# A compact state, a shorter inverse norm, a new order of engine programs and a moved weight load in a three-stage kernel

## What was changed

- The state `st` and its update `stn` hold 48 instead of 96 columns per pair of heads; the mask `own` and the zeros are gone. `ks`, `state` and `out_state` make one product per head instead of one per pair.
- The inverse norm takes four operations of VectorE instead of six; a small bias in ScalarE's square root takes the place of the clamp.
- TensorE, VectorE, ScalarE and GpSimd go through the parts of a step in another order.
- In the expert stage SyncE issues the third expert's load after it has signalled experts 0 and 1.

```diff
-        kst = sb("kst", [128, 2, G * PAIRS, 2, HALF])
+        kst = sb("kst", [128, 2, G * H, D])
-        st = sb("st", [128, 2, G * PAIRS, 2, HALF])
-        stn = sb("stn", [128, G * PAIRS, 2 * D])
+        st = sb("st", [128, 2, G * PAIRS, D])
+        stn = sb("stn", [128, G * PAIRS, D])
...
 # ScalarE, roots
-                nc.scalar.activation(nrm[:, 1, :], nrm[:, 0, :], ACT.Sqrt).then_inc(root_done, 1)
+                nc.scalar.activation(nrm[:, 1, :], nrm[:, 0, :], ACT.Sqrt, bias=tiny[:, 0:1], scale=0.25).then_inc(root_done, 1)
...
 # ScalarE, order
-            kT_copy(0, 0)
             for t in range(-1, NS + 2):
-                kT_copy(t + 1, 1)
+                pt_copy(t - 1, 6)
+                kT_copy(t + 1, 0)
                 p_copy(t, 1)
                 x0_copy(t - 1)
+                kT_copy(t + 1, 1)
...
 # VectorE, inverse_norms
-                nc.vector.tensor_scalar(nrm[:, 2, :], nrm[:, 1, :], 1e-30, None, ALU.max).then_inc(newton, 1)
-                nc.vector.reciprocal(inv, nrm[:, 2, :]).then_inc(newton, 1)
-                nc.vector.tensor_tensor(inv, inv, nrm[:, 0, :], ALU.mult).then_inc(newton, 1)
-                nc.vector.tensor_tensor(inv, inv, nrm[:, 2, :], ALU.add).then_inc(newton, 1)
-                nc.vector.tensor_scalar(nrm[:, 2, :], inv, 0.5, 1e-6, ALU.mult, ALU.add).then_inc(newton, 1)
+                nc.vector.reciprocal(inv, nrm[:, 1, :]).then_inc(newton, 1)
+                nc.vector.scalar_tensor_tensor(inv, nrm[:, 0, :], 0.25, inv, ALU.mult, ALU.mult).then_inc(newton, 1)
+                nc.vector.scalar_tensor_tensor(nrm[:, 2, :], inv, 1e-6, nrm[:, 1, :], ALU.add, ALU.add).then_inc(newton, 1)
                 nc.vector.reciprocal(inv, nrm[:, 2, :]).then_inc(norm_done, 1)
...
 # VectorE, state
-                    nc.vector.tensor_tensor(heads(stn, g, PAIRS), bank[:, 6 + g, 0:DM].rearrange("p (a e) -> p a e", a=PAIRS),
-                                            wide(own, PAIRS), ALU.mult).then_inc(stn_out, 1)
+                    nc.vector.tensor_copy(heads(stn, g, PAIRS), bank[:, 6 + g, 0:PAIRS * D].rearrange("p (a d) -> p a d", a=PAIRS)).then_inc(stn_out, 1)
...
 # VectorE, order
             for t in range(-1, NS + 2):
+                r0(t - 1)
                 merge(t, 1)
-                gram(t + 1, 0)
+                norms(t + 2)
                 merge(t, 2)
                 resid(t - 1)
+                gram(t + 1, 0)
+                solved(t - 1)
                 merge(t, 3)
                 gram(t + 1, 1)
-                solved(t - 1)
-                norms(t + 2)
+                state(t - 1)
+                gram(t + 1, 2)
                 merge(t, 4)
-                gram(t + 1, 2)
+                gram(t + 1, 3)
                 base(t + 1, 0)
-                state(t - 1)
-                gram(t + 1, 3)
                 merge(t, 5)
                 inverse_norms(t + 2)
                 base(t + 1, 1)
                 merge(t, 6)
-                r0(t)
...
 # TensorE, ks
-                    for a in range(PAIRS):
-                        last = mm(bank[:, 6 + g, 96 * a:96 * a + 96], kqT[:, u, PAIRS * g + a, 1, :], st[:, u, PAIRS * g + a, :, 0:D], start=True, stop=True)
-                    last.then_inc(ks_ready, 1)
+                for turn in range(2):
+                    if turn:
+                        pe.wait_ge(ks_half, s + 1)
                     for a in range(PAIRS):
+                        for g in range(G):
+                            hh = g ^ turn
+                            h, rows = 2 * a + hh, slice(HALF * hh, HALF * hh + D)
+                            last = mm(bank[:, 6 + g, D * h:D * h + D], kqT[rows, u, PAIRS * g + a, 1, :], st[rows, u, PAIRS * g + a, :], start=True, stop=True)
+                            if a == PAIRS - 1 and turn:
+                                last.then_inc(ks_ready, 1)
+                    if not turn:
+                        last.then_inc(ks_half, 1)
...
 # TensorE, state and out_state
-                        last = mm(bank[:, 6 + g, 96 * a:96 * a + 96], kst[:, s % 2, PAIRS * g + a].rearrange("p h d -> p (h d)"),
-                                  x1[:, DM * g + 96 * a:DM * g + 96 * a + 96], start=True, stop=True)
+                        for hh in range(2):
+                            h = 2 * a + hh
+                            last = mm(bank[HALF * hh:HALF * hh + D, 6 + g, D * a:D * a + D], kst[:, s % 2, H * g + h, :],
+                                      x1[:, DM * g + D * h:DM * g + D * h + D], start=True, stop=True)
...
-                    mm(bank[:, 6 + g, C * a:C * a + C], st[:, s % 2, PAIRS * g + a].rearrange("p h d -> p (h d)"), qT[:, PAIRS * g + a, :],
-                       start=a == 0, stop=False, skip_group_check=True)
+                    for hh in range(2):
+                        rows = slice(HALF * hh, HALF * hh + D)
+                        mm(bank[rows, 6 + g, C * a:C * a + C], st[rows, s % 2, PAIRS * g + a, :], qT[rows, PAIRS * g + a, :],
+                           start=a == 0, stop=False, skip_group_check=True)
...
 # TensorE, the new order of a step
             for t in range(0, NS + 2):
                 ax(t - 1)
                 gram(t + 1, 0)
                 merge_p(t, 2)
                 apply_inverse(t - 1, r1h, r1h_out, x1_ready)
                 merge_y(t, 3)
                 gram(t + 1, 1)
                 state(t - 1)
                 merge_p(t, 3)
                 gram(t + 1, 2)
                 merge_y(t, 4)
                 out_state(t - 1, 0)
                 gram(t + 1, 3)
                 merge_p(t, 4)
                 out(t - 1, 0)
                 merge_y(t, 5)
                 base(t + 1, 0)
                 out_state(t - 1, 1)
                 merge_p(t, 5)
                 out(t - 1, 1)
                 merge_y(t, 6)
                 base(t + 1, 1)
                 ks(t)
                 merge_p(t, 6)
                 merge_y(t + 1, 1)
                 kT(t + 2, 0)
                 merge_p(t + 1, 1)
                 apply_inverse(t, r0h, r0h_out, x0_ready)
                 kT(t + 2, 1)
                 merge_y(t + 1, 2)
...
 # experts, SyncE
             for e in range(BUFS - 1):
                 load(e)
-            sp.wait_ge(gathered, 16)
-            load(BUFS - 1)
             for e in range(NE):
+                if e == BUFS - 1:
+                    sp.wait_ge(gathered, 16)
+                    load(e)
                 if e == BUFS:
                     sp.wait_ge(routed, 1)
```

More of the change, by code:

```diff
@@ L60, in attention @@
     ALU, ACT, AX = mybir.AluOpType, mybir.ActivationFunctionType, mybir.AxisListType
-    ident, own = cf[:, 0:128], cf[:, 512:608]
+    ident = cf[:, 0:128]
     with ExitStack() as ctx:
@@ L77, in attention @@
         kb = sb("kb", [128, G * PAIRS, 2, HALF])
-        kst = sb("kst", [128, 2, G * PAIRS, 2, HALF])
+        kst = sb("kst", [128, 2, G * H, D])
         spare = sb("spare_a", [128, G * H])
+        tiny = sb("tiny", [128, 1])
         bv = sb("bv", [128, G * DM])
@@ L107, in attention @@
             sem(n) for n in ("ah_done", "al_done", "base_done", "baseT_ready", "baseT_out"))
-        pool_set_up, low_set_up, high_set_up = sem("pool_set_up"), sem("low_set_up"), sem("high_set_up")
+        pool_set_up, low_set_up, high_set_up, tiny_set_up = sem("pool_set_up"), sem("low_set_up"), sem("high_set_up"), sem("tiny_set_up")
         y_ready, yh_out, p_ready, p_out, pt_ready, pt_out = (sem(n) for n in ("y_ready", "yh_out", "p_ready", "p_out", "pt_ready", "pt_out"))
-        ks_ready, r0s_out, r0h_out = (sem(n) for n in ("ks_ready", "r0s_out", "r0h_out"))
+        ks_half, ks_ready, r0s_out, r0h_out = (sem(n) for n in ("ks_half", "ks_ready", "r0s_out", "r0h_out"))
         x0_ready, x0_out, ax_ready, r1h_out = (sem(n) for n in ("x0_ready", "x0_out", "ax_ready", "r1h_out"))
@@ L146, in held @@
         def held(s, g):
-            return heads(st[:, s % 2], g, PAIRS)[:, :, :, 0:D]
+            return heads(st[:, s % 2], g, PAIRS)
         block = ctx.enter_context(nc.Block())
@@ L230, in normalised @@
             def normalised(s, dst):
-                return nc.gpsimd.tensor_tensor(dst[:, :, :, 0:D], kraw[:, s % 3, :].rearrange("p (a h d) -> p a h d", h=2, d=D),
+                return nc.gpsimd.tensor_tensor(dst, kraw[:, s % 3, :].rearrange("p (a h d) -> p a h d", h=2, d=D),
                                                per_head(nrm[:, 3 + s % 2, :]), ALU.mult)
@@ L239, in keys @@
                     pool.wait_ge(kT_ready, s * 4)
-                normalised(s, kn).then_inc(kn_done, 1)
+                normalised(s, kn[:, :, :, 0:D]).then_inc(kn_done, 1)
                 pool.wait_ge(kn_done, s + 1)
@@ L248, in state_keys @@
                     pool.wait_ge(st_ready, (s - 1) * G)
-                normalised(s, kst[:, s % 2]).then_inc(kst_done, 1)
+                normalised(s, kst[:, s % 2].rearrange("p (a h) d -> p a h d", h=2)).then_inc(kst_done, 1)
             def values(s):
@@ L279, in advance @@
```

(95 more changed lines are left out.)

## The computation

```python
# attention: q, k, v [4, 8, 768, 48], beta [4, 8, 768]
k_n = k / (norm(k) + 1e-6)
for t in range(768):                       # state [4, 8, 48, 48]
    y[t] = q[t] @ state
    state = state + beta[t] * outer(k_n[t], v[t] - k_n[t] @ state)
x = y, as rows [3072, 384]
x = relu(x @ w_in) ** 2 @ w_out            # w_in [384, 2048]
chosen = x @ w_skip > 0                    # experts: w1 [8, 384, 1024], w2 [8, 1024, 384]
e = argmax(x @ w_gate); p = softmax(x @ w_gate)[e]
out = x; out[chosen] += p * (relu(x @ w1[e]) @ w2[e])
```

## Baseline

| what | number |
| --- | --- |
| median of 3 runs | 1052.78 us (1050.55 to 1054.39) |
| profiled execution: its own time | 1054.95 us |
| profiled execution: span of the trace | 1053.1 us |
| TensorE (PE) busy over the span | 954.0 us, 91% |
| VectorE / ScalarE / GpSimd busy | 597.0 / 490.2 / 287.3 us |
| attention, 200 to 225 us: PE, VectorE busy, granted clock | 24.20, 19.34 of 25 us, 1.00 |
| one attention step (`low_part` begins at 195.93 and at 222.81 us) | 26.9 us |
| 700 to 850 us: PE busy, granted clock | 103.15 of 150 us, 0.84 |
| 900 to 1053 us: PE busy | 143.84 of 153 us |

### One profiled run, no edit

How to read it: one execution, slowest core, us unless ns; L and a number is a source line. 1 busy time by engine, 2 the same in 40 slices (tenths; PEclk the granted TensorE clock), 3 DMA queues, 4 the chain that set the end, 5 groups by cost and what they waited for, 6 DMA issues and landing times. The chain is left out here.

```text
span 1053.1 us, 23791 instructions
## 1 busy us (share of the span) xinstructions
PE 954.0 (91%) x8819; PEld 816.8 (78%) x8820; DVE 597.0 (57%) x1121; ACT 490.2 (47%) x874; POOL 287.3 (27%) x263
## 2 busy tenths in 40 slices
PE   5689999999999699999999999999961499999996
PEld 3578888888888588888888888888850388888986
DVE  6567777777776376544545445454446145445443
ACT  3466666666667465434434444344330133333332
POOL 5656666666654000000000000000000122322322
PEclk9889999999999999999999999999995699999999
DMA  5112233223211589466675675756549977771260
GB/s 146 47 47 77 78 77 77 78 78 74 64 34 33 152 281 309 173 250 210 209 239 179 229 242 206 244 205 213 214 153 388 341 265 277 267 276 38 73 230 13
DMA packets 97271, 178.69 MB, mean 170 GB/s; under 512 B 7866, under 2 KB 66546, under 8 KB 97200
## 3 DMA queue, kind: packets, MB, share of 16 engines
q1 hardware_dynamic: 93968, 170.33, 48.4%
q0 software_dynamic: 2944, 6.75, 1.9%
q10 hardware_dynamic: 288, 0.61, 0.2%
HBM read 111.14 MB, written 68.92 MB: 171 GB/s over the span
## 5 line engine op out<-in xcount | busy, mean ns | idle before, releaser
L963 DVE TENSOR_TENSOR g<-r 128x512 f32<-128x512 f32 x96 | 66.4, 692 | 177.1 <-ACT r L901 176.8
L901 ACT ACTIVATE r<-bank_d 128x512 f32<-128x512 f32 x96 | 57.4, 598 | 211.1 <-PE bank_d L1012 211.1
L1365 POOL MEMSET xg<- 128x393 f32 x1 | 0.4, 427 | 453.6 <-POOLq L756 453.6
L1010 PE MATMUL bank_d<-xh,wi_l 128*128 128x512 f32 x288 | 114.8, 399 | 8.3 <-DVE wi_l L945 8.3
L1010 PE MATMUL bank_d<-gh,wo_l 128*128 128x512 f32 x288 | 112.9, 392 | 0.0
L1011 PE MATMUL bank_d<-xl,wi_h 128*128 128x512 f32 x288 | 112.8, 392 | 0.0
L1012 PE MATMUL bank_d<-xh,wi_h 128*128 128x512 f32 x288 | 112.6, 391 | 0.0
L1011 PE MATMUL bank_d<-gl,wo_h 128*128 128x512 f32 x288 | 112.3, 390 | 0.0
L1012 PE MATMUL bank_d<-gh,wo_h 128*128 128x512 f32 x288 | 112.2, 390 | 0.0
L335 ACT ACTIVATE P<-bank_a 128x512 f16<-128x512 f32 x120 | 66.8, 600 | 86.1 <-PE bank_a L612 86.1
L465 DVE TENSOR_TENSOR yh<-bank_a,ch 128x512 f16<-128x512 f32 x144 | 92.4, 682 | 21.8 <-PE bank_a L594 21.8
(11 more groups left out here) (184 smaller groups left out, 2178.2 us busy)
## 6 DMA issues: line engine op xcount, KB each, us to landing
er<-w SPq DMA_DIRECT2D x48, 512.0 KB, 5.2
w_high<-eh SPq DMA_DIRECT2D x48, 512.0 KB, 2.7
w_low<-el SPq DMA_DIRECT2D x48, 512.0 KB, 3.9
w1h<-w_high SPq DMA_DIRECT2D x8, 1536.0 KB, 7.2
w1l<-w_low SPq DMA_DIRECT2D x8, 1536.0 KB, 10.6
w2h<-w_high SPq DMA_DIRECT2D x8, 1536.0 KB, 15.0
w2l<-w_low SPq DMA_DIRECT2D x8, 1536.0 KB, 18.8
x_rows<-row SPq DMA_DIRECT2D x24, 196.5 KB, 3.3
```

Of the source, the lines that this page charges most:

```text
L901: nc.scalar.activation(r[:, f % 2], bank[:, f % 4, :], ACT.Relu).then_inc(r_done, 1)
L963: nc.vector.tensor_tensor(g[:, f % 2], r[:, f % 2], r[:, f % 2], ALU.mult).then_inc(g_done, 1)
L1010: mm(dst, al, bh, start=first, stop=False)
```

## Timing with the edit

Run time went down by 1.8%.

The changed kernel takes 1033.05 us (median of 4 runs, 1032.41 to 1034.86), where the kernel before took 1053.0 us beside it. The ratio is 0.9815, with a 95% interval from 0.9802 to 0.9829: 20 us faster. The profiled span went from 1053.1 to 1031.6 us.

What follows compares the result with a forecast made beforehand. The prediction took TensorE to set the pace in attention and, once its first expert product starts, the end. It summed -12 us at the expert start and -6 us in attention to -18 us: 1035 us, range 1024 to 1045.

Steps and rivals of the forecast that it cites:

- the moved weight load: Start of the expert stage: first product no longer waits for SyncE's signal behind the third expert's load; -12 us, counted whole.
- 6 us on attention: Attention: compact state's longer products against the new order and less VectorE work, net -0.5 us in each of 12 steps.
- the order's gain: Attention: fewer waits of TensorE, and VectorE losing two small operations and half of each state copy; -0.8 us a step.
- The early steps: First steps of attention: no term of their own, counted at the same net -0.5 us as each of the 12 steps.
- The compact state's net: Attention products: `out_state` about 2.2 us, `state` about 1.6, `ks` 1.9 to 2.7; about +0.3 us a step.
- The step on the third load: Expert stage: the third load starts a little later, but is not needed until two experts are worked through; no cost counted.
- The bound that did not come: Attention: doubled small float32 products cost about 2.5 us a step, +30 us, new order gives nothing back; about 1071 us.

## Review

### Why the prediction was right in its total and wrong in its parts

The prediction said 1035 us and the time is 1033.05, a gain of 20 us. It had put 12 us on the moved weight load and 6 us on attention. Attention gave 20.1 us by the traces and the expert stage 2.1: the total came out by luck, because the two errors cancelled.

**The main cause of the outcome is the new order of the engine programs in attention.** With the wide state put back (one product per pair of heads, all else as changed) the kernel took 1028.3 us, better than the full change; with the compact state alone in the old kernel it took 1058.75 us. Undoing the shorter norms cost 3.7 us, undoing the moved load 1.3 us. In attention alone, with the wide state and so the products of before, the dense stage starts at 344.7 us instead of 367.5, 22.8 us earlier; the shorter norms have 2.4 us of that by the trace without them (349.8 against 347.4), if the parts add, and the order is left with about 20. That share is a difference: the new order on all engines was not run without the shorter norms. The order cannot be had on one engine: with TensorE in one order and the other engines in the other, steps took about 44 us instead of 26.9.

**The size of the order's gain was the mis-sized term.** The prediction estimated 0.8 us a step, from TensorE's idle time of 0.8 us in 25, "and more inside the pipelined groups". With the same products as before, the steady step (from one `low_part` to the next, in the middle of attention) fell from 26.93 to 25.55 us, 1.38 us: 0.78 from idle time (5.26 to 0.56 us in six steps) and 0.6 from busy time (156.32 to 152.73 us), although no work was taken away. VectorE had waited 13.2 us in these six steps for the products `ks`, and TensorE 3.3 us for VectorE's masks; in the new order VectorE waits 3.9 us for `ks`, and no product of TensorE waits for a mask. The 0.6 us are best explained by how a group is counted, busy until its last product has left the array, so that busy time held part of the waits; that is argued, not shown. The Trainium skill, "Trainium Kernel Development and Optimization", states under Performance Expectations, on reading a trace, that matmul busy time is a bad metric for how close a kernel is to roofline, because matmuls are pipelined; the fall in busy time with the same products agrees.

**The early steps were in the sum only as ordinary ones.** The prediction took 0.5 us for each of 12 steps; the first two gave 8.3 us. In the old order TensorE worked 1.90 of 4 us before the clock fell to 1.2 GHz; in the new one it worked 3.75 of 4 us, and the clock stayed at 2.4 GHz. The lower clock accounts for about 3.4 of the 8.3 us, by an estimate from its windows (0.62 and 0.53 over 4 us each). The norms' share lies here too: with six operations again, the steady step hardly changed (25.76 us), but the clock granted from 52 to 56 us was 0.78.

**The compact state's net was mis-signed by its place, not by its products.** The prediction added 0.3 us a step to the products, though its own three figures (2.2, 1.6, and 1.9 to 2.7 us) sum to between 0.3 less and 0.5 more than the old 6.03, 0.1 more in the middle. They fell by 0.7 us, since `state`, with 48 weight columns and 48 moving columns, took 0.93 us and not the estimated 1.6; `ks` at 2.25 us and `out_state` at 2.16 us came within the estimates. Yet the step is 0.15 us longer than with the wide state. The compact `ks` goes through two halves with a semaphore between them, and releases both groups only at its end. VectorE's residual then waits 1.71 us instead of 0.38, and the merge's mask waits behind it. A run with the wide state that only signalled both groups late lost 0.53 us a step, with no product longer, and its residual waited 1.27 us. Products and late release together would still leave the compact step 0.16 us shorter; the other 0.3 us fits the longer wait (1.71 against 1.27) but was not measured by itself. On the halves, the page "TensorEngine Tiling (Array Packing)" of the Trainium skill says under Gotcha 1 that different row tiles cannot access the same PSUM bank simultaneously; no run here tried `ks` without the halves. Between the traces of the change and of the change with the wide state lie 6.3 us of span: 2.7 in attention, 0.2 in the dense stage and 3.4 in the expert stage, whose code is the same. There the third slot waited 2.2 us for its weights instead of 3.5, and the 8 us behind it ran at a granted clock of 1.00 instead of 0.79, about 1.7 us by estimate. So of the 4.7 us that the compact state seems to cost, attention, where its products stand, shows 2.7 by these traces; most of the expert stage's share is that wait and the clock behind it.

**The step on the third load failed at its due date.** The prediction said that the load starts a little later but is not needed until two experts have been worked through. The first half held: the first product started 10.6 us earlier in the stage. But the first two experts are one slot of 128 tokens each, so the third slot was due 21.7 us after the first product (826.11 less 3.49 less 800.93), and it stood 3.49 us waiting for the weights of expert 2, whose load had started 7 us later in the stage than before. So 12 us of removed wait became 2.1 between the traces before and after, and 1.3 where the load alone was put back. With the load issued between the two signals, 6.6 us earlier in the stage, that wait was gone, the clock behind it was 1.00 instead of 0.79, and the kernel took 1025.9 us, 7.2 us less.

**The bound that did not come:** a loss of 30 us through the doubled number of small float32 products. By the lengths of their groups the products of a step became 0.7 us shorter, not 2.5 longer.

### What to carry to other kernels

In a software pipeline of in-order engines, the gain of a new order is read from start to start of a step, not from the idle time of the engine that bounds it; and in this kernel the order of all engines is one design, which could not be changed on one of them. A faster or smaller product is worth only what its consumer gets sooner: see when each of its parts is released, before counting its length. Where a removed wait sat ahead of a stream of transfers, ask at once for the due date of the next transfer in that stream.

### What the runs showed of the hardware

Splitting float32 products per head paid in one of three places. Sixteen `state` products with 48 weight columns, in two column halves, and 48 instead of 96 moving columns, took 0.93 us against 2.00 us for eight with 128 weight columns. Sixteen `ks` products with 48 rows, but still 128 weight columns, took 2.25 us against 2.00, with a wait between their two halves in it. And sixteen `out_state` products with weights of 48 rows and 48 columns, with 128 moving columns each as before and so twice as many in all, took 2 x 1.08 us against 2.03 us for eight: there the narrower weights did not pay.

Of the four equal DMA issues of the third load, the last held SyncE's queue for 5.50 to 8.89 us in three kernels, and the first three took 0.37 to 1.81 us each: a signal that stands behind such an issue in the program is late by that time.
